# A fused gated-attention and MLP kernel with its step orders written anew

## What was changed

Both lists, PERIOD and START, hold the same steps as before in another order, and one wait is added on VectorE in `xadd`. It lets the first `xadd` of unit 1 write X[1] only when `wd_ready` stands at NW - 1 - NPE. The whole diff:

```diff
--- before.py
+++ after.py
@@ -323,14 +323,14 @@
         TREE = ("gates", "even", "odd", "self", "baseK", "baseQ", "pT", "pK", "pQ", "score", "mask", "copy")
 
         PERIOD = steps("""
-            hlo0 near0 up0 gates0 up1 sscale0 hhi0 xacc0 nsum0 hlo1 st0 hlo2 baseK0 ktr0 baseQ0 pT0 xadd0
-            pQ0 y0 sscale1 xacc1 norm0 xacc2 hlo3 kv0 hhi1 hlo4 up2 mask0 nsum1 mask1 ktok0 gates1 down0
-            hlo5 st1 pK1 neary0 up3 down1 pT1 xn0 hlo6 pQ1 up4 down2 ktr1 hhi2 score0 hhi3 xadd1 norm1 xl0
-            hlo7 pK2 up5 mask2 near1 pT2 up6 hhi4 ktok1 hhi5 pow0 mask3 down3 kv1 y1 pQ2 nsum2 down4 up7
-            xnt0 mask4 score1 up8 hhi6 down5 hhi7 up9 neary1 xh0 score2 near2 hhi8 hhi9 mask5 down6 down7
-            ktr2 hlo8 ktok2 hlo9 pow1 sscale2 pK3 xadd2 y2 copy3 kv2 pT3 pQ3 up10 st2 score3 down8 hhi10 xn1
-            pK4 up11 hhi11 pT4 xnt1 score4 xh1 norm2 pQ4 hlo10 xn2 down9 pK5 copy4 xh2 pT5 hlo11 xl1 pQ5 xl2
-            down10 copy5 xnt2 pK6 xout0 xout1 score5 pT6 xout2 neary2 pQ6 pow2 down11
+            hlo0 sscale0 up0 up1 hlo1 ktr0 hhi0 near0 xacc0 xacc1 xacc2 nsum0 y0 kv0 hlo2 up2 down0 up3 ktok0 hhi1
+            baseK0 baseQ0 pT0 pQ0 xadd0 hlo3 down1 hlo4 norm0 pK1 pT1 up4 gates0 mask0 mask1 st0 score0 down2 up5
+            gates1 nsum1 up6 hhi2 sscale1 hhi3 down3 hlo5 ktr1 neary0 y1 pow0 xn0 pQ1 hhi4 st1 near1 xadd1 kv1
+            down4 hlo6 hhi5 ktok1 hhi6 hhi7 mask2 mask3 score1 pK2 pT2 neary1 xh0 xnt0 pQ2 near2 hhi8 up7 hhi9 hlo7
+            xl0 up8 down5 nsum2 sscale2 mask4 ktok2 mask5 xh1 hlo8 hhi10 copy3 pK3 neary2 score2 hhi11 up9 down6
+            hlo9 norm1 xadd2 xn1 pT3 pQ3 ktr2 y2 xh2 st2 kv2 norm2 xn2 pK4 down7 pT4 xl1 copy4 hlo10 up10 down8 pQ4
+            hlo11 xnt1 score3 up11 down9 xout0 xout1 xl2 xnt2 score4 down10 down11 pK5 pT5 pow1 pow2 copy5 xout2
+            pQ5 pK6 pT6 score5 pQ6
             """)
 
         def only(kinds):
@@ -358,35 +358,33 @@
             return [(steps(word.split(".")[0])[0], word.split(".")[1]) for word in text.split()]
 
         START = placed("""
-            even0.a gates1.a baseK0.a baseQ0.a self0.a odd0.a warm0.0 diag0.0 even0.0 pT0.a gates1.0 pQ0.a
-            baseK0.0 pK1.a score0.a odd0.0 wsub0.0 mask0.a baseQ0.0 whi0.0 whi1.0 pT0.0 warm1.0 wlo0.0 pQ0.0
-            warm2.0 near0.1 self0.0 whi2.0 wsub1.0 mask1.a pT1.a pQ1.a score0.0 wlo1.0 wsub2.0 score1.a
-            pK1.0 wsub3.0 mask0.0 gates0.1 score1.0 pT1.0 wsub4.0 mask1.0 pQ1.0 mask2.a warm3.0 pK2.a
-            warm4.0 gates1.1 mask3.a pT2.a score2.a wlo2.0 score2.0 wsub5.0 pK2.0 warm5.0 mask2.0 pT2.0
-            pQ2.a pQ2.0 score3.a warm6.0 wsub6.0 mask3.0 mask4.a pK3.a mask5.a pT3.a pK3.0 score3.0 wlo3.0
-            pQ3.a pT3.0 wlo4.0 mask4.0 pQ3.0 pK4.a mask5.0 neary0.1 score4.a warm7.0 whi3.0 pT4.a wlo5.0
-            pQ4.a wsub7.0 score4.0 copy3.a baseK0.1 warm8.0 warm9.0 wsub8.0 whi4.0 score5.a pK4.0 copy3.0
-            copy4.a score5.0 pT4.0 pK5.a warm10.0 pQ4.0 wlo6.0 copy4.0 pow0.0 warm11.0 y0.0 copy5.a ktr0.0
-            wsub9.0 baseQ0.1 kv0.0 pK5.0 pT5.a pT5.0 score0.1 warm12.0 warm13.0 wlo7.0 ktr1.0 pQ5.a pQ5.0
-            pK6.a wsub10.0 copy5.0 ktr2.0 pT6.a kv1.0 y1.0 xadd0.0 pQ6.a pK6.0 pow1.0 warm14.0 pT6.0 pow2.0
-            ktok0.0 wsub11.0 wsub12.0 pT0.1 pQ6.0 pQ0.1 score1.1 y2.0 nsum0.1 norm0.0 xnt0.0 kv2.0
-            wsub13.0 wsub14.0 mask0.1 whi5.0 st0.0 mask1.1 wlo8.0 azero0.2 pK1.1 ktok1.0 xn0.0 pT1.1 xnt1.0 wsub15.0
-            score2.1 xacc0.0 sscale1.0 wlo9.0 pQ1.1 xnt2.0 whi6.0 xacc1.0 st1.0 norm1.0 wlo10.0 sscale2.0
-            up0.0 mask2.1 pK2.1 mask3.1 xl0.0 up1.0 pT2.1 xadd1.0 azero1.2 xacc2.0 xn1.0 score3.1 wlo11.0 near1.1
-            pQ2.1 gates0.2 norm2.0 down0.0 up2.0 xl1.0 score4.1 st2.0 xn2.0 pK3.1 xl2.0 down1.0 wlo12.0
-            whi7.0 mask4.1 pT3.1 up3.0 score5.1 ktok2.0 xh0.0 mask5.1 gates1.2 pQ3.1 xadd2.0 hlo0.0 baseK0.2
-            pK4.1 wlo13.0 wlo14.0 pT4.1 pow0.1 pQ4.1 hlo1.0 xh1.0 baseQ0.2 pK5.1 wlo15.0 azero2.2 xh2.0 hhi0.0 pT5.1
-            hhi1.0 pQ5.1 hlo2.0 wlv8.0 hlo3.0 down2.0 up4.0 whi8.0 pK6.1 copy3.1 whi9.0 hhi2.0 copy4.1
-            down3.0 up5.0 wlv9.0 ktr0.1 y0.1 up6.0 pT6.1 hhi3.0 wlv10.0 pQ6.1 pT0.2 kv0.1 copy5.1 whi10.0
-            wlv11.0 hlo4.0 pQ0.2 sscale0.1 hhi4.0 score0.2 xadd0.1 down4.0 norm0.1 up7.0 nsum1.1 neary1.1
-            hlo5.0 down5.0 ktr1.1 whi11.0 ktok0.1 hhi5.0 mask0.2 st0.1 y1.1 hhi6.0 mask1.2 sscale1.1 kv1.1
-            pK1.2 hlo6.0 xn0.1 hhi7.0 pT1.2 hlo7.0 up8.0 xnt0.1 pQ1.2 xadd1.1 ktok1.1 st1.1 score1.2 norm1.1
-            hlo8.0 mask2.2 pK2.2 xl0.1 pT2.2 pQ2.2 near2.1 xh0.1 down6.0 up9.0 mask3.2 down7.0 ktr2.1 pow1.1
-            score2.2 nsum2.1 sscale2.1 hhi8.0 mask4.2 pK3.2 kv2.1 up10.0 ktok2.1 mask5.2 xn1.1 pT3.2 hhi9.0
-            neary2.1 down8.0 hlo9.0 y2.1 st2.1 hhi10.0 hhi11.0 up11.0 xnt1.1 xh1.1 pQ3.2 score3.2 xadd2.1
-            copy3.2 copy4.2 xout0.0 hlo10.0 down9.0 norm2.1 hlo11.0 down10.0 pK4.2 xn2.1 pT4.2 pQ4.2 xout1.0
-            xl1.1 pK5.2 pT5.2 xh2.1 score4.2 down11.0 pQ5.2 pow2.1 xl2.1 pK6.2 xnt2.1 score5.2 pT6.2 xout2.0
-            pQ6.2 copy5.2
+            even0.a odd0.a gates1.a gates1.0 even0.0 diag0.0 whi0.0 baseK0.a baseQ0.a self0.a warm0.0 odd0.0
+            score0.a baseK0.0 wsub0.0 wsub1.0 near0.1 pT0.a pQ0.a warm1.0 warm2.0 baseQ0.0 pT0.0 whi1.0 wlo0.0
+            whi2.0 pK1.a wlo1.0 pQ0.0 wlo2.0 score0.0 self0.0 pT1.a pQ1.a score1.a wlo3.0 wsub2.0 wsub3.0 mask0.a
+            mask1.a pK1.0 wlo4.0 pT1.0 mask0.0 pK2.a pQ1.0 warm3.0 gates0.1 score1.0 pow0.0 mask1.0 mask2.0 wsub4.0
+            warm4.0 whi3.0 wlo5.0 pT2.a pK2.0 wsub5.0 mask2.a mask3.a mask3.0 whi4.0 score2.a pQ2.a score2.0 pT2.0
+            pQ2.0 wsub6.0 mask4.a mask5.a neary0.1 copy3.a pK3.a pT3.a pQ3.a wlo6.0 pK3.0 mask4.0 pT3.0 warm5.0
+            score3.a gates1.1 mask5.0 pQ3.0 pK4.a pT4.a nsum0.1 score3.0 wsub7.0 copy3.0 wlo7.0 whi5.0 warm6.0
+            pQ4.a baseK0.1 copy4.a copy4.0 copy5.a pK4.0 pT4.0 pQ4.0 score4.a pK5.a baseQ0.1 score4.0 wsub8.0
+            wsub9.0 pK5.0 pT5.0 pQ5.0 copy5.0 pT5.a pQ5.a pK6.a pT6.a pQ6.a warm7.0 pK6.0 warm8.0 warm9.0 score5.a
+            ktok0.0 score5.0 pT6.0 pT0.1 pQ6.0 pQ0.1 warm10.0 warm11.0 wlo8.0 pow1.0 ktr0.0 xadd0.0 st0.0 y0.0
+            kv0.0 norm0.0 xn0.0 ktr1.0 sscale1.0 pK1.1 pT1.1 ktok1.0 wlo9.0 st1.0 warm12.0 warm13.0 score0.1
+            gates0.2 mask0.1 pQ1.1 azero0.2 ktr2.0 kv1.0 y1.0 norm1.0 xadd1.0 mask1.1 sscale2.0 wsub10.0 wsub11.0
+            xn1.0 ktok2.0 norm2.0 xn2.0 xadd2.0 warm14.0 y2.0 pK2.1 xnt0.0 score1.1 wsub12.0 wsub13.0 pT2.1 whi6.0
+            kv2.0 xnt1.0 wlo10.0 wsub14.0 wsub15.0 xh0.0 wlo11.0 wlo12.0 xl0.0 whi7.0 mask2.1 wlo13.0 xacc0.0
+            xnt2.0 pQ2.1 score2.1 xl1.0 xacc1.0 pow2.0 up0.0 up1.0 xacc2.0 mask3.1 st2.0 xl2.0 pK3.1 pT3.1 mask4.1
+            xh1.0 xh2.0 pQ3.1 score3.1 down0.0 up2.0 wlo14.0 wlo15.0 mask5.1 near1.1 score4.1 hlo0.0 wlv8.0 whi8.0
+            baseK0.2 pK4.1 down1.0 up3.0 hhi0.0 score5.1 neary1.1 whi9.0 hhi1.0 down2.0 hlo1.0 pT4.1 gates1.2 pQ4.1
+            baseQ0.2 up4.0 nsum1.1 ktr0.1 pK5.1 pT5.1 y0.1 pow0.1 pQ5.1 azero1.2 hlo2.0 pK6.1 pT6.1 pQ6.1 pT0.2
+            pQ0.2 hlo3.0 wlv9.0 kv0.1 wlv10.0 xadd0.1 copy3.1 copy4.1 hhi2.0 hhi3.0 copy5.1 norm0.1 down3.0 up5.0
+            whi10.0 sscale0.1 wlv11.0 score0.2 hlo4.0 ktr1.1 st0.1 mask0.2 whi11.0 mask1.2 up6.0 pK1.2 pT1.2
+            ktok0.1 hhi4.0 azero2.2 ktok1.1 hhi5.0 hhi6.0 hhi7.0 xh0.1 hlo5.0 xn0.1 xadd1.1 near2.1 y1.1 kv1.1
+            pQ1.2 down4.0 sscale1.1 st1.1 up7.0 hhi8.0 hhi9.0 hlo6.0 hlo7.0 xl0.1 norm1.1 ktok2.1 mask2.2 mask3.2
+            pK2.2 pT2.2 xnt0.1 score1.2 pQ2.2 down5.0 up8.0 nsum2.1 pK3.2 down6.0 pT3.2 hlo8.0 ktr2.1 score2.2
+            up9.0 down7.0 up10.0 down8.0 mask4.2 y2.1 kv2.1 xn1.1 hhi10.0 hlo9.0 mask5.2 up11.0 score3.2 pQ3.2
+            hhi11.0 sscale2.1 down9.0 hlo10.0 down10.0 copy3.2 xadd2.1 pow1.1 norm2.1 xh1.1 xn2.1 pK4.2 st2.1
+            xnt1.1 copy4.2 score4.2 pT4.2 xh2.1 xout0.0 hlo11.0 xnt2.1 pQ4.2 neary2.1 xl1.1 pK5.2 pT5.2 pQ5.2
+            copy5.2 pow2.1 down11.0 xl2.1 pK6.2 pT6.2 xout1.0 xout2.0 score5.2 pQ6.2
             """)
 
         LOADS = placed("""
@@ -866,6 +864,7 @@
                     dve.wait_ge(x_free, u.count(1, 1))
                     if u.index == 1:
                         dve.wait_ge(wp_done, 2 * NPE)
+                        dve.wait_ge(wd_ready, NW - 1 - NPE)
                 of = pair[0][:, :, 0:NP * D].rearrange("p par (j d) -> p j par d", d=D)
                 to, near_y = (a.rearrange("p (j par d) -> p j par d", par=2, d=D) for a in (X[u.par][:, c], YN[:, c]))
                 tt(to, of, near_y, ALU.add).then_inc(x_ready, 1)
```

## What the kernel has to compute

```python
# attention: B, H, S, D = 4, 8, 768, 48
f = 1 / (1 + exp(-f_logit))
for t in range(S):
    state = f[:, :, t, :, None] * state + einsum('bhd,bhe->bhde', k[:, :, t], v[:, :, t])
    y[:, :, t] = einsum('bhd,bhde->bhe', q[:, :, t], state)
# MLP: x is y as (4, 768, 384)
xn = (x - mean(x)) / sqrt(var(x) + 1e-6) * g_ln
x = x + maximum(xn @ w_ch1, 0) @ w_ch2          # 384 -> 1536 -> 384
# second block
h = maximum(x @ w_in, 0)                        # 384 -> 1024
conv_out = sum over k of conv_w[k] * (h shifted by k - 1)
out = (h * sigmoid(conv_out)) @ w_out           # 1024 -> 384
```

## Baseline

| what | value |
|---|---|
| median of 3 runs | 723.59 us (719.46 to 728.85) |
| the profiled execution: time | 722.64 us |
| the profiled execution: span | 720.9 us |
| TensorE matmul busy | 701.8 us (97%) |
| TensorE weight load busy | 654.6 us (91%) |
| VectorE busy | 531.4 us (74%) |
| ScalarE busy | 316.3 us (44%) |
| GpSimd busy | 153.6 us (21%) |
| share of TensorE in the chain that ended last | 85% |
| share of VectorE in that chain | 10% |

### One profiled run, no edit

The page is one execution under the profiler, slowest core; times in us unless marked ns, Lnnn a source line. Parts: engine busy times, 40 slices in busy tenths (PEclk is TensorE's granted clock), DMA queues, the critical chain, the costliest instruction groups (busy, mean ns, idle before and its releaser), DMA issues.

```text
span 720.9 us, 21089 instructions
## 1 busy us (share of the span) xinstructions
PE 701.8 (97%) x9230; PEld 654.6 (91%) x9230; DVE 531.4 (74%) x990; ACT 316.3 (44%) x607; POOL 153.6 (21%) x173
## 2 busy tenths in 40 slices
PE   5999999999999999999999999999999999999998
PEld 4678899899999999999999999999899999999997
DVE  5889889688688778868868874525487776777764
ACT  3357421611521341242251151134477676676764
POOL 4102114243144143323333324300000000000000
PEclk9999999999999999999999999999999999999999
DMA  8425220522422242143232221144101020220111
GB/s 327 146 90 203 110 81 27 173 89 101 160 108 101 101 165 100 58 166 115 87 122 89 68 79 57 57 150 134 54 19 52 24 76 1 76 76 1 38 39 38
DMA packets 23228, 67.67 MB, mean 94 GB/s; under 512 B 3808, under 2 KB 14816, under 8 KB 23136
## 3 DMA queue, kind: packets, MB, share of 16 engines
q1 hardware_dynamic: 23136, 66.32, 26.6%
HBM read 56.86 MB, written 9.45 MB: 92 GB/s over the span
## 4 chain that ended last, share of the span: by engine, by line
PE 85%; DVE 10%; issue 3%; ACT 1%; DMA 1%; SPq 0%; DVEq 0%; ACTq 0%
PE bank L1133 14%; PE bank L1135 12%; PE bank L1134 12%; PE bank L1328 9%; PE bank L1330 9%; PE bank L1329 9%; PE bank L1026 7%; PE bank L1072 3%; DVE Q L802 2%; PE bank L962 2%; PE bank L1066 2%; DVE ST L886 1%; PE bank L1103 1%; PE bank L1127 1%; PE bank L1042 1%
## 5 line engine op out<-in xcount | busy, mean ns | idle before, releaser
L696 ACT ACTIVATE HHI<-bank 128x384 fp32r<-128x384 f32 x96 | 47.3, 493 | 201.7 <-PE bank L1135 201.6
L1305 DVE SCALAR_TENSOR_TENSOR TB<-HB,CW,TB 128x440 f32<-128x440 f32 x112 | 75.8, 677 | 50.2 <-ACT TB L1268 48.2
L1133 PE MATMUL bank<-XH,W1H 128*128 128x384 f32 x288 | 99.6, 346 | 3.8 <-DVE XL L924 2.1
L1133 PE MATMUL bank<-HHI,W2H 128*128 128x384 f32 x288 | 100.1, 348 | 0.0
L1135 PE MATMUL bank<-HHI,W2L 128*128 128x384 f32 x288 | 96.5, 335 | 0.1
L1135 PE MATMUL bank<-XH,W1L 128*128 128x384 f32 x288 | 96.5, 335 | 0.0
L1134 PE MATMUL bank<-HLO,W2H 128*128 128x384 f32 x288 | 96.3, 334 | 0.0
L1134 PE MATMUL bank<-XL,W1H 128*128 128x384 f32 x288 | 96.3, 334 | 0.0
L928 DVE SCALAR_TENSOR_TENSOR HLO<-bank,HHI 128x384 fp32r<-128x384 f32 x96 | 52.3, 554 | 50.0 <-ACT HHI L696 49.2
L1026 PEld LDWEIGHTS bank<-Q,K 48*64 48x64 f32 x3840 | 64.2, 142 | 14.6 <-issue 14.5
L1026 PE MATMUL bank<-Q,K 48*64 48x32 f32 x3840 | 69.1, 226 | 2.8 <-DVE Q L802 1.3
(11 more groups left out here) (129 smaller groups left out, 1383.9 us busy)
## 6 DMA issues: line engine op xcount, KB each, us to landing
NEAR<-near SPq DMA_DIRECT2D x21, 960.0 KB, 4.7
K<-k SPq DMA_DIRECT2D x7, 768.0 KB, 4.8
F<-f SPq DMA_DIRECT2D x7, 768.0 KB, 6.5
Q<-q SPq DMA_DIRECT2D x7, 768.0 KB, 4.7
V<-v SPq DMA_DIRECT2D x8, 576.0 KB, 6.2
x2d<-X SPq DMA_DIRECT2D x8, 576.0 KB, 4.2
XB<-x2d SPq DMA_DIRECT2D x6, 663.0 KB, 5.9
out<-OB SPq DMA_DIRECT2D x6, 660.0 KB, 4.5
```

Source lines behind the costliest of these rows:

```text
L696: nc.scalar.activation(HHI[:, g % RA], ub[g % 2][:, 0:T], ACT.Relu).then_inc(hh_ready, 1)
L1133: mm(dst, ah, bh, start=start, stop=False, **kw)
L1305: nc.vector.scalar_tensor_tensor(out=TB[:, g % RB], in0=HB[:, g % RB, tap:tap + TB_], scalar=CW[:, g, tap:tap + 1], in1=TB[:, g % RB], op0 ...
```

## Expected

The prediction took TensorE to bound the repeated part and saw more room in the opening: 723.6 us less 0.5 us for the periods and 1.5 us for the opening gave 721.6 us; it predicted 721.5 us, range 715 to 729 us.

## On the chip

The kernel now needs 1.0% more time.

The changed kernel takes 729.57 us, the median of 12 runs (726.66 to 731.76), and the kernel before took 720.47 us in the 12 runs beside it (718.36 to 728.85). The ratio is 1.0105, with a 95% interval of 1.0074 to 1.0135: slower by about 1%. The profiled execution of the changed kernel took 727.25 us, with a span of 725.5 us.

A forecast was written before the change was run, and what follows sets the result against it.

The forecast's parts named there:

- TensorE bounds the repeated part, and the new period gains 0.5 us: Repeated periods: TensorE busy 59.00 of 60 us, so at most 5 us to win; 0.5 us gain forecast over all periods.
- The narrow place is the last score step before ktr0: Period's end: only up0 and up1, 3.1 us, now cover pK, pT and pQ before ktr0; said to fit narrowly.
- The opening has room, 1.5 us come back: Opening: two slow score steps sped up or hidden return 2.4 us, less some 1 us, counted as 1.5 us gain.
- The granted clock reads 1.00 throughout: Opening: clock read as 1.00 although score steps take 2.79 us against 1.60 us later; a reason to limit the gain.
- The added wait and collisions cost 1 us: Opening: the added wait and new collisions take some 1 us off the 2.4 us that would come back.
- The strongest way to the other side is about 730 us: Periods: two score stretches run out of cover, each costing TensorE 0.5 us twice in six periods; opening gains nothing; about 730 us.

## Afterwards

### Why the prediction was wrong

The forecast was 721.5 us, a gain of 2 us on a kernel before taken at 723.6 us (three executions), with 715 to 729 us as the range. The kernel before took 720.47 us in the twelve executions of the comparison, and the changed kernel 729.57 us, slower by 1.05% (0.74 to 1.35%): a loss of 7.5 us by that ratio and 9.1 us between the medians.

**The main cause is the new order of the opening.** Alone, with the old period, it made the kernel 0.95% slower (0.59 to 1.30%, 726.91 us beside 720.22 us). The new period alone made it 0.23% slower (from 0.17% faster to 0.62% slower), which is no measured loss. From 50 us on TensorE's longest waits for another engine in the opening are for VectorE (1.76 and 1.56 us in the changed kernel), and the new order makes VectorE lose time. From the variance of the first norm to the last mask of unit 1, nearly the same VectorE steps took 25.9 us in the changed kernel and 21.0 us in the kernel before. It was 1.7 us ahead of the kernel before at the start of that stretch and 3.2 us behind at its end.

The larger part are longer steps. VectorE's steps on SBUF now stand beside GpSimd's products: the two operations that scale the state took 2.06 us for 0.71 us, two xn 0.98 and 1.15 us for 0.48 us, a pT 1.06 us for 0.25 us. All longer steps of the stretch sum to 3.8 us over their short times, against 1.0 us in the kernel before. So the new order adds 2.8 us of longer steps, and 1.8 us of these come from GpSimd's list: it now has the power of the first variance ahead of the products of one chunk's neighbour term. VectorE had given these products their scores by 40.7 us, but GpSimd stood idle until the variance came at 54 us, and made them right then. No run put that one step back. With the products of two chunks cut to one column the stretch took 23.0 us, and the new opening cost 0.28% (0 to 0.56%) instead of 0.95%. The same cut in the kernel before gained 0.31% (0.02 to 0.59%). The times, 4.8 us less 2.2 us, fit the 2.8 us of the traces, but are too uncertain to show them.

The smaller part are waits. An xn now stands right behind its norm, and waits 0.66 to 0.67 us for GpSimd to raise the variance to its power, twice in that stretch and once behind it; VectorE also waits 0.42 us for TensorE there. What these waits cost the kernel is not shown. Two xn put right behind their norms in the old opening cost 1.16% (0.49 to 1.84%), 728.12 us beside 720.06 us, but one of them then waited 2.53 us and the granted clock fell twice. The same two put later in the new opening left it at 0.76% (0.49 to 1.04%), which cannot be told from 0.95%, and there other steps had become longer instead.

**Step by step.**

- "TensorE bounds the repeated part, and the new period gains 0.5 us." The bound is right: TensorE is busy over 96% there in both kernels. No gain came. In the times the new period alone cannot be told from the old one. The traces speak for a small loss: TensorE's idle time from 180 to 420 us grew from 2.5 to 5.6 us, and the five periods took 291.5 and 292.4 us in the two kernels with the new period, 286.9 to 290.0 us in the six with the old one.
- "The narrow place is the last score step before ktr0." That wait never showed. The prediction looked at the end of the list only. The new waits are ahead of score1, where y1, kv1 and down4 leave too little behind y1 for the xadd that frees the bank (0.59 to 0.69 us in four periods), ahead of y2 (0.47 to 0.48 us in three), and ahead of score2 for a pQ (0.88 and 1.34 us, once each). To move up7 ahead of score1 and sscale2 behind its masks took the first two kinds away and put 1.8 to 2.0 us ahead of score2 in every period: the kernel then took 736.43 us. What counted there was VectorE's chain between two scores, and the cover given to one score was taken from the next.
- "The opening has room, 1.5 us come back." This is the step that failed. It priced TensorE's idle and slow stretches, 2.6 us and 1.2 us a score step, as if TensorE's order were what bounds the opening. It had read VectorE busy 9.07 of 10 us there and used it only to make the gain smaller; GpSimd's order it did not look at. In place of 1.5 us gained, the new opening alone cost 0.95%, 6.7 us between the medians. The profiled execution of the changed kernel did have the full clock from 19.8 us on, with two falls until 43.7 us, where the kernel before had it from 43.2 us. That is not the new order's doing, as three kernels with the old opening had it from 19.9 to 21.4 us on (the new period alone, the two xn moved, the products short). Nor did it reach the end: the first product of the MLP started at 74.68 us after and at 74.53 us before, and TensorE then waited 1.56 us for a mask of VectorE.
- "The granted clock reads 1.00 throughout." It did, and it was misread. A score step took 2.79 us where it later takes 1.60 us, and a product of 384 columns in the weight split 1.65 us for a pair where it later takes 0.81 us. The record of the clock in the kernel before simply begins at 43.2 us, and the windows ahead of it show 1.00. The Trainium skill, "TensorE: Matmul & The Clock Gate", What's actually happening, has a cold TensorE at half its clock; the pair's 1.65 to 0.81 us agrees with that.
- "The added wait and collisions cost 1 us." The wait costs nothing that the trace shows: ahead of the first xadd of unit 1 no idle time is put down to it. The collisions cost several times that: with GpSimd's products cut to one column the new opening took 4.8 us less (0.67%, uncertain by 0.45%).
- "The strongest way to the other side is about 730 us." Its time is close to what was measured, by luck: it put the whole loss in the periods and nothing in the opening, and the loss came in the opening.

**What stays open.** With GpSimd's products short, the new opening is still 0.6% above the old one. The traces show candidates: three waits of VectorE for GpSimd's power, 2.0 us in all, which the old opening does not have, and a stop of TensorE for 1.87 us in the middle of y1.0 with no semaphore in it (1.89 us in the changed kernel; in the kernel with the new opening alone a stop of 1.53 us stands ahead of the score behind it). No kernel with the old opening has such a stop of over 0.2 us between 45 and 90 us. How much each is worth was not measured. The fall of the granted clock at 81.2 us cost an estimated 1.7 us in the profiled run (3.4 us at half speed). It is not the new opening's alone, as the kernel with only the new period had one at 72.6 us and was not slower by a measured amount.

### What to carry to other kernels

Before an order is changed, ask which engine the stretch waits for, and follow that engine's own list step by step: how many microseconds stand between a step and the result that it needs from another engine, and which engine shares its memory access meanwhile. Idle or slow time on another engine is no room. When a wait is covered by moving a step, look at what that step covered before.

### What the runs showed of the hardware

- **VectorE beside GpSimd.** A VectorE operation with both inputs in SBUF took up to some four times as long while GpSimd's products ran: the state scaling 2.06 us for 0.72 us a pair, pT of 96 outputs 1.06 us for 0.25 us, pK 1.46 to 1.75 us for 0.95 us. With the products at one column all were short. Masks, which read PSUM, kept their 0.55 us. The Trainium skill, "SBUF — State Buffer", Who interferes with whom, says that "A DVE instruction with two SBUF inputs contends with a GpSimd instruction that reads SBUF", and that `tensor_scalar` can contend too in its 2-port modes. The traces agree with the first, and xn, a tensor_scalar, took 0.98 to 1.15 us for 0.48 us; in which mode it ran, no run here shows. A short operation can lose more than its own length: a pT of 0.25 us lost 0.81 us beside a GpSimd product of 1.6 us.
- **The clock falls behind short idle times too.** In the kernel with up7 moved, TensorE was idle 1.8 us once a period and busy otherwise, and the granted clock fell to the half in four of five periods. The idle time alone does not decide it: ahead of the first product of the MLP TensorE was idle 1.36 us in the kernel before and 1.37 us in the one with the new period alone, and the clock fell right behind in the second and not in the first.
- **A clock record may begin late.** The record of the kernel before begins at 43.2 us, and the windows ahead of it read 1.00 while 96 matmuls took 2.79 us instead of 1.60 us. Where the windows read 1.00 at the start of a span, the length of a known matmul says which of the two levels it is (1.2 or 2.4 GHz).
